# Linear attention, a softplus layer and a gated layer: another place and time for the last stage's first tile and weights

### What does this kernel compute?

```python
# attention: q, k, v, a_re, a_im are (4, 8, 768, 48); a complex decay per token and channel
for t in range(S):
    new_re = ar * S_re - ai * S_im          # S_re, S_im: 48 x 48 states of each head
    new_im = ar * S_im + ai * S_re
    S_re, S_im = new_re + k[t] (outer) v[t], new_im
    y[t] = q[t] @ S_re
x = y as (3072, 384)
h = x @ w_in                                # (3072, 2048)
x2 = softplus(h) @ w_out                    # (3072, 384)
out = (((x2 @ w1) * (x2 @ w2)) @ w3) @ w_out2   # w1, w2: 384 x 1024; w3: 1024 x 1024; w_out2: 1024 x 384
```

### What was edited?

x2's first tile gets two tiles of its own (`x2f_l`, `x2f_h`) over memory of the attention stage. SyncE asks for the first two row blocks of w1, x2's first tile and w34, in this order, as soon as attention is over, and for the store of x2's tile 6 after them. The first tile is split in the last slot after step 6, and w34 after step 7. TensorE's first tile of the last stage stands outside the loop, since it reads other tiles.

```diff
+        x2f_l, _ = sb("x2f_l", [P, G, T2], F32R, at=at2 + 8 * DF2)
+        x2f_h, _ = sb("x2f_h", [P, G, T2], F32R, at=at2 + 8 * DF2 + 4 * G * T2)
...
 # SyncE
             slot(NT - 2, True, False)
-            store_x2(NT - 2)
-
-            wait(yz_mm, NG * NT)
-            wait(w34_wr, 16)
-            eng.dma_start(w34l[:, :, :].bitcast(F32), w34_scr.rearrange("c p n -> p c n")).then_inc(w34_ld, 16)
-            for i in range(2 * G):
+            def load_w2(i):
                 if i >= 2:
                     wait(w2_lo, i - 1)
                 eng.dma_start(w12r[:, i % 2, :], (w1, w2)[i // G][P * (i % G):P * (i % G) + P, :])\
                     .then_inc(w2_ld[i % 2], 16)
+            def load_x2_first():
+                eng.dma_start(x2f_l[:, :, :].bitcast(F32), x2_scr[:, :, 0:T2].rearrange("g p t -> p g t")).then_inc(x2f_ld, 16)
+
+            wait(yz_mm, NG * NT)
+            for i in range(NG):
+                wait(y_wr[i], y_landed(i) * NT)
+            for i in range(2):
+                load_w2(i)
+            load_x2_first()
+            wait(w34_wr, 16)
+            eng.dma_start(w34l[:, :, :].bitcast(F32), w34_scr.rearrange("c p n -> p c n")).then_inc(w34_ld, 16)
+            store_x2(NT - 2)
+            for i in range(2, 2 * G):
+                load_w2(i)
...
             x2_landed(NT - 2)
-            with eng.If(which == 0):
-                wait(p_mm, 2 * NP1 * NT)
-                load_x2(0, 0)
             store_x2(NT - 1)
...
 # ScalarE
+            def split_x2_first(times):
+                eng.wait_ge(x2f_ld, 16 * times)
+                act(x2f_h[:, :, :], x2f_l[:, :, :].bitcast(F32), ACT.Copy).then_inc(x2f_hi, 1)
...
                     elif weights and j == 2 * G:
+                        split_x2_first(1)
+                    elif weights:
                         w34_high()
...
-            with eng.If(which == 0):
-                split_x2(0, 0)
-                x2_out(NT - 1)
+            x2_out(NT - 1)
...
 # VectorE
+            def low_x2_first(times):
+                eng.wait_ge(x2f_hi, times)
+                ve.tensor_tensor(x2f_l[:, :, :], x2f_l[:, :, :].bitcast(F32), x2f_h[:, :, :].bitcast(F32), ALU.subtract)\
+                    .then_inc(x2f_lo, 1)
...
                     elif weights and j == 2 * G:
+                        low_x2_first(1)
+                    elif weights:
                         w34_low()
...
-            low_x2(0, 0)
             tile2(0, 0)
...
 # TensorE
-            def up2(t, u, m):
+            def up2(t, u, m, first=False):
                 if m == 0:
-                    eng.wait_ge(x2_lo, t + 1)
+                    if first:
+                        eng.wait_ge(x2f_lo, 1)
+                    else:
+                        eng.wait_ge(x2_lo, t)
+                xh, xl = (x2f_h, x2f_l) if first else (x2h[:, u], x2l[:, u])
...
+            tile2(0, 0, first=True)
             with eng.Fori(0, NT2 // 2 - 1) as t2:
-                tile2(2 * t2, 0)
                 tile2(2 * t2 + 1, 1)
-            tile2(NT2 - 2, 0)
+                tile2(2 * t2 + 2, 0)
             tile2(NT2 - 1, 1, last=True)
```

More of the change, by code:

```diff
@@ L218, in build @@
         x2_ld = [sem("x2_ld0"), sem("x2_ld1")]
+        x2f_ld = sem("x2f_ld")
+        x2f_hi = sem("x2f_hi")
+        x2f_lo = sem("x2f_lo")
         x2_hi = sem("x2_hi")
@@ L288, in general_path_vector @@
                 eng.wait_ge(x2_wr[mo], 16 * NT + 16)
+            eng.drain()
             ve.memset(gs[:, 7, :, :], 0.0)
@@ L793, in split_x2 @@
             def split_x2(t, u):
-                eng.wait_ge(x2_ld[u], 8 * t + (16 if u == 0 else 8))
+                eng.wait_ge(x2_ld[u], 8 * t + (0 if u == 0 else 8))
                 act(x2h[:, u, :, :], x2l[:, u, :, :].bitcast(F32), ACT.Copy).then_inc(x2_hi, 1)
+            def split_x2_first(times):
+                eng.wait_ge(x2f_ld, 16 * times)
+                act(x2f_h[:, :, :], x2f_l[:, :, :].bitcast(F32), ACT.Copy).then_inc(x2f_hi, 1)
             def w34_high():
@@ L876, in _ @@
                     slot(n, False, False, False, nxt=False, prev=False)
-                split_x2(0, 0)
+                split_x2_first(2)
             def out_tile(t, u):
@@ L1246, in _ @@
                     slot(n, False, False, False, False, nxt=False)
+                low_x2_first(2)
             def low_x2(t, u):
-                eng.wait_ge(x2_hi, t + 1)
+                eng.wait_ge(x2_hi, t)
                 ve.tensor_tensor(x2l[:, u, :, :], x2l[:, u, :, :].bitcast(F32), x2h[:, u, :, :].bitcast(F32),
@@ L1446, in _ @@
                 eng.wait_ge(x2_ev, 2 * G * NT + G)
+                eng.wait_ge(x2f_lo, 2)
             eng.wait_ge(w2_lo, 2 * G)
@@ L1462, in up2 @@
                     for g in range(G):
-                        last = mm3(ps_ab[m % 2][w], w12h[:, g, w, ms], w12l[:, g, w, ms], x2h[:, u, g, :],
-                                   x2l[:, u, g, :], g == 0, g == G - 1)
+                        last = mm3(ps_ab[m % 2][w], w12h[:, g, w, ms], w12l[:, g, w, ms], xh[:, g, :], xl[:, g, :],
+                                   g == 0, g == G - 1)
                 last.then_inc(ab_mm, 1)
@@ L1481, in down2, with tile2 @@
                     last.then_inc(ab_free, 1)
-            def tile2(t, u, last=False):
+            def tile2(t, u, first=False, last=False):
                 for m in range(NM2):
                     if m + 2 < NM2:
-                        up2(t, u, m + 2)
+                        up2(t, u, m + 2, first)
                     elif not last:
@@ L1490, in tile2 @@
                     down2(t, m)
-            up2(0, 0, 0)
-            up2(0, 0, 1)
+            up2(0, 0, 0, True)
+            up2(0, 0, 1, True)
             eng.wait_ge(w34_lo, 1)
             eng.wait_ge(x2_ev, G * NT + G)
+            tile2(0, 0, first=True)
             with eng.Fori(0, NT2 // 2 - 1) as t2:
-                tile2(2 * t2, 0)
                 tile2(2 * t2 + 1, 1)
-            tile2(NT2 - 2, 0)
+                tile2(2 * t2 + 2, 0)
             tile2(NT2 - 1, 1, last=True)
```

### Where does the old version spend its time?

The page is one execution under the profiler, slowest core; times in us unless marked ns, Lnnn a source line. Parts: engine busy times, 40 slices in busy tenths (PEclk is TensorE's granted clock), DMA queues, the critical chain, the costliest instruction groups (busy, mean ns, idle before and its releaser), DMA issues.

```text
span 1005.0 us, 14523 instructions
## 1 busy us (share of the span) xinstructions
PE 912.0 (91%) x5442; PEld 830.3 (83%) x5442; DVE 607.9 (60%) x974; ACT 428.6 (43%) x618; POOL 70.3 (7%) x56
## 2 busy tenths in 40 slices
PE   0974839999999899999899999987999999999998
PEld 0543739889989899899899999987888888888887
DVE  5977878999898898899889633345121212121211
ACT  3152254574674564763855654676111121202011
POOL 0000000000000000000000000000222222222221
PEclk9985569999999999999999999998999999999999
DMA  9666075372380570570660630232101010101000
GB/s 337 230 198 180 19 198 121 104 172 82 122 212 24 149 194 13 154 193 13 187 157 12 170 83 13 70 137 70 32 1 63 1 63 0 63 0 63 1 32 32
DMA packets 98663, 99.52 MB, mean 99 GB/s; under 512 B 6944, under 2 KB 91936, under 8 KB 98592
## 3 DMA queue, kind: packets, MB, share of 16 engines
q1 hardware_dynamic: 98592, 98.59, 33.9%
HBM read 63.96 MB, written 29.88 MB: 93 GB/s over the span
## 4 chain that ended last, share of the span: by engine, by line
PE 63%; DVE 21%; DVEq 5%; ACT 4%; issue 3%; DMA 2%; ACTq 1%; SPq 0%
PE ps_p L1285 8%; PE ps_p L1286 8%; PE ps_p L1287 8%; PE ps_ay L1321 4%; PE ps L1285 4%; PE ps L1287 4%; PE ps L1286 4%; PE ps L1477 3%; PE ps L1475 3%; PE ps L1476 3%; DVE sp L1166 2%; PE ps_ay L1286 2%; PE ps_ay L1287 2%; PE ps_ay L1285 2%; DVE an L998 2%
## 5 line engine op out<-in xcount | busy, mean ns | idle before, releaser
L1285 PE MATMUL ps_p<-x1h,win_h 128*128 128x384 f32 x336 | 118.3, 352 | 20.4 <-DVE sp L1166 20.4
L629 POOL TENSOR_TENSOR abl<-ab,abh 128x512 fp32r<-128x512 f32 x48 | 69.4, 1446 | 927.9 <-DVE abh L1267 927.9
L1285 PE MATMUL ps<-g_h,wo_h 128*128 128x384 f32 x384 | 132.5, 345 | 0.0
L1287 PE MATMUL ps<-g_h,wo_l 128*128 128x384 f32 x384 | 129.3, 337 | 0.0
L1286 PE MATMUL ps<-g_l,wo_h 128*128 128x384 f32 x384 | 129.1, 336 | 0.0
L1286 PE MATMUL ps_p<-x1l,win_h 128*128 128x384 f32 x336 | 113.9, 339 | 0.0
L1287 PE MATMUL ps_p<-x1h,win_l 128*128 128x384 f32 x336 | 113.8, 339 | 0.0
L1321 PE MATMUL ps_ay<-stq,stk 96*128 96x128 f32 x384 | 57.5, 298 | 33.6 <-DVE am L1120 12.8
L1258 DVE TENSOR_TENSOR ab<-ps_ay,bc 128x512 f32<-128x512 f32 x24 | 16.6, 693 | 117.0 <-ACT bc L894 117.0
L745 ACT ACTIVATE g_h<-sp 128x768 fp32r<-128x768 f32 (+1 forms) x71 | 55.4, 781 | 74.1 <-DVE sp L1166 74.1
L1285 PEld LDWEIGHTS ps_p<-x1h,win_h 128*128 128x128 f32 x336 | 64.1, 191 | 24.7 <-DVE sp L1166 24.4
(11 more groups left out here) (147 smaller groups left out, 2057.9 us busy)
## 6 DMA issues: line engine op xcount, KB each, us to landing
qk_scr<-tt SPq DMA_DIRECT2D x16, 576.0 KB, 4.6
stq<-qk_scr SPq DMA_DIRECT2D x48, 192.0 KB, 4.9
qk_scr<-pp SPq DMA_DIRECT2D x16, 576.0 KB, 4.1
stk<-qk_scr SPq DMA_DIRECT2D x48, 192.0 KB, 4.5
an<-in_a_re SPq DMA_DIRECT2D x8, 576.0 KB, 4.0
an<-in_a_im SPq DMA_DIRECT2D x8, 576.0 KB, 5.1
qk<-in_q SPq DMA_DIRECT2D x8, 576.0 KB, 7.4
qk<-in_k SPq DMA_DIRECT2D x8, 576.0 KB, 8.8
```

What stands on the lines that cost most here:

```text
L629: tensor_tensor(abl[:, m % AR, :], ab[:, m % 2, :], abh[:, m % AR, :].bitcast(F32), ALU.subtract).then_inc(ab_lo, 1)
L1285: mm(o, wh, xh, start=start, stop=False)
L1287: return mm(o, wl, xh, start=False, stop=stop)
```

### How fast was the old version?

| | |
|---|---|
| median of 3 runs | 1007.0 us (1006.96 to 1007.83) |
| profiled execution's own time | 1006.83 us |
| its span in the profile | 1005.0 us |
| busy: TensorE, VectorE, ScalarE, GpSimd | 912.0, 607.9, 428.6, 70.3 us |
| TensorE's granted clock, mean | 0.956 |
| eighteen matmuls of 384 columns, from the start of one group to the next, 664.88 to 668.02 | 3.14 us |
| eighteen matmuls of 512 columns, 707.30 to 711.38 | 4.08 us |
| granted clock 655 to 660, 660 to 670, 670 to 690 | 1.00, 0.83, 1.00 |
| granted clock 690 to 700, 700 to 705, 705 to 710 | 0.91, 0.50, 0.99 |

### Did it help?

The edit saved 0.68% of the run time.

| | before | with the change |
|---|---|---|
| median | 1006.98 us (1006.17 to 1007.83, 4 runs) | 1000.62 us (999.48 to 1001.37, 4 runs) |
| ratio | | 0.9932, 95% interval 0.9917 to 0.9946 |
| span in the profile | 1005.0 us | 999.6 us |
| TensorE's mean granted clock | 0.956 | 0.959 |

The kernel is faster by 6.4 us, clear of noise. The forecast was 9.7, and the median lies 0.1 us above the range's upper end.

What follows compares the result with a forecast made beforehand. TensorE was taken to bound the kernel apart from two idle stretches: 4.5 us in the last slot and 6.7 at the border, together 11.2 at best, less 1.5 allowed: 1007.0 - 9.7 = 997.3 us, range 995.3 to 1000.5.

Steps and rivals of the forecast that it cites:

- The last slot, 4.5 us from the early row blocks: Last slot: asking for w1's rows at the end of attention removes TensorE's 2.83 us stop and 1.67 of slow clock.
- x2 ready when TensorE is: Border of the stages: x2's first tile, split earlier, is ready at about 696.4, against TensorE done at 696.32.
- w34's split in the shadow of the first two up-products: After the border: w34 has 8.2 us of two up-products to be split in and needs about 4.5 behind x2.
- At best 11.2 us: Last slot and border together: 4.5 us plus 6.7 us gained, before any allowance for flag and branch.
- The allowance of 1.5 us for the flag and the branch: Border: TensorE's flag reading and branch, hidden in the 5.12 us wait until now, were allowed 1.5 us.
- that the clock would not fall behind so short a stop: Border: a short stop should not halve TensorE's clock, so the 1.78 us lost there goes.
- The 0.42 us that VectorE showed at that place: Border: VectorE's issue time at the flag and branch, 0.42 us, behind a long operation that hid the rest.
- the 0.2 that was to be left of the wait: Border: TensorE's 5.12 us wait for x2's first tile falls to about 0.2 us.
- the 5.2 forecast for it: Border: 4.9 us of wait plus 1.78 of slow clock, 6.7 us, less the 1.5 allowed.
- The rival, slower at 1008 us from a delayed attention tile and a stop of over 5 us at the branch: Attention's end and border: earlier loads delay the last tile, the branch stops TensorE, clock halved; 1008 us, slower's chance 0.02.

### Why was the prediction right in direction and too high in size?

The main cause of the gain: SyncE now asks for the first row blocks of w1 ahead of w34 and of x2's store, as soon as attention is over, so ScalarE doesn't wait 4.61 us for them and TensorE doesn't stop for 2.83 us in the last slot. With that order of the queue alone the kernel took 1002.53 us beside 1007.12, 4.6 us less; the other part, x2's first tile in a buffer of its own and split before w34, gave 2.58 us in the trace. What kept the gain at 6.4 us is that TensorE now stops at the border for its jump over the general path: with flag and branch left out of TensorE's program the changed kernel took 996.07 us, 4.6 less than 1000.62.

- **The last slot, 4.5 us from the early row blocks: right.** The sum was the stop of 2.83 and 1.67 lost to a half clock behind it. The traces show 4.49 for the changed kernel and 4.49 for the kernel with SyncE's new order alone, whose median is 4.6 us lower. Whether the store or w34 had held the row blocks was not tried apart; by estimate from the loads' times, the 6.7 us of w34's load made most of it. ScalarE still had 0.7 to 0.9 us to spare in each step, so nothing else took the place of that wait.
- **x2 ready when TensorE is: right.** The forecast was 0.1 us after the end of TensorE's last down-product. It was ready 0.2 us before that end (693.26 and 693.45), with one short hand-over where two of 0.1 to 0.2 us had been reckoned. w34's split in the shadow of the first two up-products held TensorE nowhere.
- **At best 11.2 us: right as a sum.** Without flag and branch on TensorE the gain was 1007.12 - 996.07 = 11.05 us, with an interval of 9.0 to 13.4 us.
- **The allowance of 1.5 us for the flag and the branch, and that the clock would not fall behind so short a stop: this step failed.** The 0.42 us that VectorE showed at that place was no measure: it stood behind a subtraction of 3.36 us that hid the rest, as the prediction itself said, and the allowance had no other source. On TensorE the stop was 2.60 us, and the granted clock fell to 0.50 behind it, eighteen matmuls in 5.80 us for 4.08. The term was 4.3 us (2.60 + 1.72). Against the 1.5 allowed and the 0.2 that was to be left of the wait, that is 2.6 us too little, and by so much the border's share of 2.58 missed the 5.2 forecast for it. The forecast gain of 9.7 was 3.3 above the measured 6.4; the 0.7 that is left lies within the scatter of the medians. That a short stop leaves the clock alone was not refuted: it held for a stop of 1.02 us, but this one was 2.60.
- **What the stop is made of.** With the flag read 19 us earlier the stop was 1.02 us (one execution, 996.08 us); with the read and no branch 0.06 (one execution, 995.42 us); with read and branch but 288 matmuls fewer to jump over also 0.06 (995.57 us, 4 runs). So it is a chain: read the flag, then jump, then fetch what lies at the target. One instruction packet of 0.02 MB stood 2.7 to 2.8 us ahead of the first matmul with the change and with the early read, and none near it with the short jump. Over the whole execution that queue has 42 packets with the change and with the early read and 39 in the three kernels without the long jump, and these five differ in TensorE's program alone. So the three packets more are for TensorE, and that the one at the border is among them is inferred from its time. The Trainium skill, "Runtime: NRT & Kernel Launch", section "Instruction fetch mechanics", says that a taken branch whose target isn't in the current 2-page window "forces a DMA fetch of the target page before execution can continue". The traces agree: a packet and a stop of 2.60 us with the long jump, neither with the short one (0.06). The Trainium skill, "Advanced Engine Details and Errata", section "Control Flow Timing", gives a compare-and-branch 108 ns. The short jump, which left a stop of 0.06 us, doesn't contradict it; the long one cost 1.02 us even with the flag read early.
- **The rival, slower at 1008 us from a delayed attention tile and a stop of over 5 us at the branch: not borne out.** From 640 to 645 us, when the early loads ran, the transfers reached 395 GB/s, and TensorE was busy for all 5.00 us of it. The stop was 2.60 us.

Before the change the same jump lay inside the wait of 5.12 us for x2 and cost nothing there: its instruction packet stood at 695.5 us, and 2.75 us later, at about 698.3 by estimate, TensorE would have been free, 3.1 us before its next matmul at 701.44. The change took the wait that covered it. How far a jump has to be before it stops the engine was not tried.

### What carries over to other kernels?

Before a wait is taken away, ask what else the engine does during it: a flag's read, a branch and the fetch of its target are no busy time, and here they showed, as "issue", only once the wait was gone. Where a rarely taken path lies between two stages of the bounding engine, keep its code short there (2.60 us of stop against 0.06 here), or read the flag well ahead, which took the stop from 2.60 to 1.02 us. And order a DMA queue by what is needed first: 4.6 us came from two small loads put ahead of a large one and of a store that waited for its data.

### What did the runs show of the hardware that was not expected?

- On TensorE a register's read from SBUF left a stop of only 0.06 us when its value was unused, and so did the read with a short jump on it. With the jump over 288 matmuls the read right ahead added 1.58 us (2.60 against 1.02 with the read 19 us earlier).
- The granted clock fell to 0.50 for some microseconds at stops of 2.60, 2.83 and 5.1 us: behind the first two, and with 5.1 us already during the stop (0.50 from 699 to 701 us before the change). That cost 1.7 to 2.4 us. At a stop of 1.02 us it stayed at 1.00 in the one execution that was profiled. A stop that is shortened can so give back more than its own length.
- The same code ahead of the change took 1.62 us longer in the changed kernel's profiled execution than in that of before (up to 3.5 us between the seven kernels' executions, 633.53 to 637.01), and single times of one kernel lie up to 3.7 us apart (993.71 to 997.37). Effects of 1 us are read from the stretches of a trace here, not from the spans.
